# State sum ahead of y's low half on VectorE, rank products behind the output products on TensorE

## What was changed

On VectorE, in the mixed loop, the state sum of a chunk stands in front of the low half of its y. On TensorE the rank products (two of 24 columns each) stand behind the slot's output products, in slot 2 of groups 2 to 7 and in slot 7 of the last group. All waits stay with the work they belong to.

```diff
                             turn_rk(m)
                         for m in at(score_at, n):
                             scores(m)
-                    if f == 2 and 2 <= G < NG:
-                        pe.wait_ge(s_g0, n)
-                        rank(routes(first, G) - 2, *route_bank(first, G, n))
                     if G == NG - 1:
                         if f == 2:
                             turn_x2(n // FT - 1, TURN6)
                         if f == 4:
                             logit_sums(0, LOGIT6)
-                        if f == 7:
-                            rank(routes(first, G) - 1, *route_bank(first, G, n))
                         if f == 12:
                             turn_g(0, 0, 0)
                     if n >= lo + LAG or (not first and n >= LAG):
                         out_part(n - LAG)
+                    if f == 2 and 2 <= G < NG:
+                        pe.wait_ge(s_g0, n)
+                        rank(routes(first, G) - 2, *route_bank(first, G, n))
+                    if f == 7 and G == NG - 1:
+                        rank(routes(first, G) - 1, *route_bank(first, G, n))
...
                     if not first:
                         for m in at(sum_at, n - 1):
-                            y_lo(m)
                             if more(m):
                                 state_sum(m)
+                            y_lo(m)
```

## The program it belongs to

```python
# 1. recurrence, batch 4, heads 8, seq 768, head_dim 48
for t in range(S):
    cur = einsum('bhd,bhe->bhde', u[None] * k[t], v[t])
    y[t] = einsum('bhd,bhde->bhe', r[t], state + cur)
    state = w[t][..., None] * state + einsum('bhd,bhe->bhde', k[t], v[t])
# 2. dense MLP on the 3072 rows of 384: hidden size 2048, leaky slope 0.01
h = x @ w_in
x2 = maximum(0.01 * h, h) @ w_out
# 3. top-1 routed MLP, 8 experts, hidden size 1024
logits = normalized(x2) @ normalized(expert_emb).T / tau
e = argmax(logits); gate = softmax(logits)[e]
out = gate * (maximum(x2 @ w1[e], 0) @ w2[e])
```

## The kernel as it stood

| | before |
|---|---|
| time, median of 3 | 840.05 us (839.87 to 840.52) |
| time of the profiled execution | 839.8 us |
| its span | 838.0 us |
| TensorE matmul busy | 820.6 us (98%) |
| VectorE busy | 547.8 us (65%) |
| ScalarE busy | 439.9 us (52%) |
| GpSimd busy | 203.8 us (24%) |
| TensorE on the chain that ended last | 91% of the span |

### Profiler output for the unedited kernel

How to read it: one execution, slowest core, us unless ns; L and a number is a source line. 1 busy time by engine, 2 the same in 40 slices (tenths; PEclk the granted TensorE clock), 3 DMA queues, 4 the chain that set the end, 5 groups by cost and what they waited for, 6 DMA issues and landing times.

```text
span 838.0 us, 17878 instructions
## 1 busy us (share of the span) xinstructions
PE 820.6 (98%) x5709; PEld 770.7 (92%) x5709; DVE 547.8 (65%) x1296; ACT 439.9 (52%) x924; POOL 203.8 (24%) x286
## 2 busy tenths in 40 slices
PE   6999999999999999999999999999999999999996
PEld 5899999999999999999999999999989998898896
DVE  6888687678789688779778755636462512545463
ACT  5675464364464475465446435554563533565573
POOL 5511111121103012112112001312363323334423
PEclk9999999999999999999999999999999999999999
DMA  9991121264231221132110001514531512475382
GB/s 206 233 240 37 39 70 35 52 101 61 54 67 39 41 70 38 39 70 51 38 25 31 1 15 31 169 38 121 181 124 38 185 47 94 138 257 202 109 295 62
DMA packets 141289, 78.52 MB, mean 94 GB/s; under 512 B 111470, under 2 KB 129237, under 8 KB 141074
## 3 DMA queue, kind: packets, MB, share of 16 engines
q1 hardware_dynamic: 132386, 64.79, 30.2%
q0 software_dynamic: 4544, 10.85, 4.0%
q10 hardware_dynamic: 4272, 1.82, 1.0%
HBM read 112.90 MB, written 11.63 MB: 149 GB/s over the span
## 4 chain that ended last, share of the span: by engine, by line
PE 91%; ACT 2%; issue 2%; SPq 2%; DVE 1%; DMA 1%; POOL 0%; DVEq 0%; ACTq 0%; POOLq 0%
PE bank L1015 24%; PE bank L994 23%; PE bank L1067 13%; PE bank L1103 13%; PE bank L887 3%; PE bank L920 3%; PE bank L948 3%; PE bank L1084 3%; PE bank L943 2%; PE bank L928 1%; PE bank L1049 1%; PE bank L957 1%; SPq L439 1%; DMA stage<-in_moe_w_dram 1%; DMA wraw<-in_moe_w_in_dram 1%
## 5 line engine op out<-in xcount | busy, mean ns | idle before, releaser
L994 PE MATMUL bank<-xhl,WRh 128*128 128x384 f32 x768 | 218.3, 338 | 0.2 <-issue 0.2
L1360 ACT COPY gw<-bank 128x384 f32<-128x384 f32 x128 | 61.6, 481 | 158.7 <-PE bank L994 158.4
L994 PEld LDWEIGHTS bank<-xhl,WRh 128*128 128x128 f32 x768 | 141.2, 188 | 0.4 <-issue 0.4
L1015 PE MATMUL bank<-WRh,gh 128*128 128x384 f32 x384 | 136.4, 355 | 0.0
L994 PE MATMUL bank<-xhl,WRl 128*128 128x384 f32 x384 | 130.1, 339 | 0.0
L1015 PE MATMUL bank<-WRh,gl 128*128 128x384 f32 x384 | 129.7, 338 | 0.0
L1015 PE MATMUL bank<-WRl,gh 128*128 128x384 f32 x384 | 129.6, 337 | 0.0
L1663 DVE SCALAR_TENSOR_TENSOR gw<-gw 128x384 f32<-128x384 f32 x128 | 72.9, 570 | 62.1 <-ACT gw L1360 62.1
L1670 DVE TENSOR_TENSOR gl<-gw,gh 128x384 fp32r<-128x384 f32 x128 | 78.9, 616 | 47.2 <-ACT gh L1366 44.9
L1366 ACT CAST gh<-gw 128x384 fp32r<-128x384 f32 x128 | 65.4, 511 | 70.5 <-DVE gw L1663 58.2
L1838 DVE TENSOR_TENSOR hl<-bank,hh 128x512 fp32r<-128x512 f32 x56 | 36.1, 686 | 84.8 <-ACT hh L1401 84.5
(11 more groups left out here) (196 smaller groups left out, 1635.5 us busy)
## 6 DMA issues: line engine op xcount, KB each, us to landing
stage<-in_moe_w_dram SPq DMA_DIRECT2D x96, 768.0 KB
Wn<-in_w_dram SPq DMA_DIRECT2D x24, 192.0 KB, 2.7
Kn<-in_k_dram SPq DMA_DIRECT2D x24, 192.0 KB, 3.5
Vn<-in_v_dram SPq DMA_DIRECT2D x24, 192.0 KB, 3.1
x_moe<-x2s SPq DMA_DIRECT2D x24, 192.0 KB, 2.7
Rn<-in_r_dram SPq DMA_DIRECT2D x21, 192.0 KB, 3.4
wraw<-in_moe_w_out_dram SPq DMA_DIRECT2D x4, 768.0 KB, 7.3
eraw<-in_moe_w_dram SPq DMA_DIRECT2D x4, 768.0 KB, 8.8
```

Source lines behind the costliest of these rows:

```text
L994: mm = pe.matmul(bank[F_BANK[n % 2]][:, 0:GN], win(t_)[:, f // 4, k_, cols], xhl[G % 2][:, a, k_, :], start=(k_ == 0 and n_ == 0), stop=(k ...
L1015: mm = pe.matmul(bank[O_BANK[i]][:, 0:DM], a[:, z, cols], wout(t_)[:, f, :], start=(f == 0 and n_ == 0), stop=(f == FT - 1 and n_ == 2))
L1360: act.copy(gw[:, n % 2, :], bank[F_BANK[n % 2]][:, 0:GN]).then_inc(s_g0, 1)
```

## A guess before measuring

The prediction took TensorE, busy for 98% of the span, as the bound. Waits of 0.4 + 0.6 = 1.0 us off 840.05 us gave a forecast of 839.0 us, range 838.2 to 840.0 us.

## Measured

Change in run time: -0.19%.

The changed kernel took 838.5 us (median of 15 runs, 837.72 to 840.5); the kernel before took 840.18 us in the 15 runs beside it. The ratio is 0.9981, with a 95% interval of 0.9974 to 0.9988, or 1.0 to 2.2 us off.

A forecast was written before the change was run, and what follows sets the result against it.

The forecast's parts named there:

- TensorE bounds it, and a gap closed in its queue shortens the whole: Whole kernel: TensorE, busy 98% of the span, bounds it; the change is worth only idle time taken from its queue.
- State sum first is worth 0.4 us in slot 4: Slot 4: Rn transposes start some 0.6 us sooner, Kn transposes near 48.85 instead of 49.25; net gain about 0.4 us.
- In the later passes nobody waits for either, so the order is free: Passes after slot 4: nothing waits for the state sum or y's low half, so their order gains or costs nothing.
- The rank products' wait is worth 0.5 to 0.6 us: Rank products on TensorE: their wait for route_a's one-hot, 0.6 us in two places, should shrink by 0.5 to 0.6 us.
- The products' own time moves and stays, VectorE gets no new wait: Rank products keep their own time in the new place; VectorE reads the ranks one or two slots later without new waiting.
- The feared gap of 0.2 us between output and feature products at each of seven places: Strongest counter-case: 0.2 us opened around the moved rank products in 7 places costs 1.4 us, giving about 840.5 us; slower 0.03.

## Looking back

### Why the prediction was right in its direction and too small in its size

**The cause.** The kernel became 1.7 us faster (840.18 to 838.5 us) because TensorE, which bounds it, stopped waiting for VectorE at five of the mixed loop's 128 slots (8 groups of 16 slots; a slot is the feature and output products of one hidden tile): three times, in slots 4, 52 and 84, for a chunk's state sum Sx in front of the Rn transposes of the next chunk (0.44, 0.34 and 0.34 us) and twice, in slots 114 and 119, for the one-hot in front of the rank products of the last group (0.52 and 0.49 us), 2.1 us by the starts of its instructions. With the new orders put in at those five places alone the kernel took 838.19 us; with them everywhere except there it took 840.45 us, as before.

**TensorE bounds it, and a gap closed in its queue shortens the whole: right.** Its busy time hardly moved (820.6 to 820.4 us) while the span fell by 1.8 us. The rest of the 2.1 us is in stretches that the change does not touch: in the execution after, the first feature product came 0.16 us later, the routed part, up to the start of the last matmul, lasted 0.2 us longer, and what follows that matmul 0.1 us less. In single traces of four kernels with only parts of the change the first of these came 0.0 to 0.5 us later than in the kernel before, and the second was 0.6 us shorter to as long, in no order that fits their parts; I take them as scatter between executions, and their cause stays open.

**State sum first is worth 0.4 us in slot 4: right.** The Rn transposes were to start 0.6 us sooner and the Kn transposes, held by y's low half, about 0.4 us sooner. The wait for Sx fell from 0.98 to 0.38 us, and the slot shortened by 0.44 us.

**"In the later passes nobody waits for either, so the order is free": this step failed.** In slots 52 and 84 the Rn transposes waited for Sx too: they started 0.15 us behind its end, as in slot 4, and 0.34 us each could be won. With the state sum first alone, these two slots and slot 4 got shorter, no others, and the kernel took 839.39 us. The prediction took the list of matmul waits for complete. It reckons idle time from the end of the matmul ahead as the profile draws it, and these products are drawn 0.34 us long while they start every 0.17 to 0.18 us. A hold-up of about 0.3 us between two starts leaves 0.15 us of idle, and idle of that size did not reach the list. The row of the weight load showed it, as 0.44 us, under "issue". Why these two passes: both come behind the end of a batch. Chunks 12 and 18 start with no state, so their sums lack the 16 products with the carried state St (in slot 35, where they are done, drawn 1.09 us long), and TensorE reaches the transposes sooner; and from group 2 on VectorE has the ranking work of `route_b` (ranks to list positions) in front of y's low half. Group 1 has the first of these two and not the second, groups 2, 4 and 6 the second and not the first, and no slot of theirs changed. The rows of the kernel before give the sizes. In slot 20 (group 1) Sx was done 0.59 us before the transposes started and in slots 36, 68 and 100 (groups 2, 4 and 6) 0.85 us before; with 0.15 us of hand-over that leaves 0.44 and 0.70 us to spare. VectorE starts y's low half 0.76 us later into slot 52 than into slot 20, and the 16 products with St hold TensorE's queue for 1.02 us. 0.44 less 0.76 and 0.70 less 1.02 both give -0.32 us, an estimate of a wait of 0.32 us; it was 0.31 us (0.48 less the usual 0.17 us). So both are needed by the rows; no run took one away. Slot 4 has another cause for a late VectorE: a split of weights that takes 1.76 us (45.48 to 47.24 us before the change) stands ahead of y's low half; no run moved it.

**The rank products' wait is worth 0.5 to 0.6 us: the mechanism was right, the size about half of the true one.** The move freed 0.52 and 0.49 us in the last group. In front of the pair in slot 119 the matmul row showed 0.24 us of idle, but start to start it was 0.59 us where 0.17 us is usual, so the wait alone was 0.42 us. In slot 114 the row showed 0.34 us and the wait was 0.51 us. Held up, the pair also took longer to let the next product start, 0.46 and 0.44 us instead of 0.37 us: in slot 119 the weights of its first product were loaded from 526.38, with the product itself from 526.39, instead of 0.17 us ahead of it under the matmul before. The Trainium skill ("TensorE: Matmul & The Clock Gate", section "Architectural detail: the array is 16× 32×32, not 1× 128×128") says that TensorE's queue pulls weight loads ahead of matmuls in flight. The trace agrees: in slot 52 after, the load for the transposes starts at 248.28, beside the product of 248.27, and the first transpose only at 248.44. That the late load is the whole reason for the longer pair is read from these rows; no run parts the two.

**The products' own time moves and stays, VectorE gets no new wait: right.** In slot 2 of groups 2 to 6 the pair held the queue for 0.36 us before and after. The first product behind it takes 0.26 us instead of 0.18 us until its next one starts, and that product is now one of the next slot, so 0.08 us went from one slot to the next. VectorE began to read the ranks 0.21 us after the start of its instruction ahead, before and after, at all seven places. With the rank products moved alone the kernel took 839.56 us, all of it from the last group.

**The feared gap of 0.2 us between output and feature products at each of seven places did not open.** In groups 2 to 6 it was 0.00 to 0.02 us, and in the last group there was a gain.

In sum 1.0 us was forecast and 2.1 us of gaps were closed, 1.7 us of which stood in the median: 0.7 us from two waits that the list had not shown, and 0.4 us from a wait read off the wrong row. The forecast gave 87% to a change of under 0.2%; the measured one is 0.19%, with an interval from 0.12 to 0.26%, so it stands at that bound and not well inside it. The interval of the gain, 1.0 to 2.2 us, takes in the 2.1 us of gaps. The time, 838.5 us, lies in the stated range of 838.2 to 840.0 us. That is in part luck: with all of the 2.1 us in the median it would have been 838.05 us, just under the range.

### What to carry to other kernels

On a TensorE that is nearly full, measure a wait from the start of one matmul to the start of the next, less the usual spacing, and read the weight load's idle time beside it. The idle time of a matmul row leaves out about the difference between the drawn length and the spacing of the products ahead, and hides waits shorter than that: at the four places read here it was 0.16 to 0.18 us too short (slot 4: 0.98 us named, 1.14 us by the starts), and the weight load's was 0.12 to 0.15 us too long. Look for such waits not in one pass but in each kind of pass: those where the engine that waits has less to do, or the one that is awaited has more. Put first, on the engine that delivers, what is awaited first, and send behind a long block what waits for a late input and whose own result nobody needs soon.

### What was not expected

- A wait in an ordered queue costs more than its length. Held by a late one-hot, the two rank products (24 columns each) took 0.44 and 0.46 us instead of 0.37 us until the next product could start; held by a late Sx in slot 52, the Rn transposes took 0.47 instead of 0.44 us. In both the weight load then starts only 0.01 to 0.03 us ahead of its product instead of 0.16 to 0.17 us.
- Matmul rows overlap: products of 384 columns start every 0.17 to 0.18 us and are drawn 0.34 us long. The Trainium skill ("Perfetto Trace Analysis", section "Tensor Engine Instruction (MATMUL, LD_WEIGHTS)") says that the profiler estimates the end of a TensorE instruction rather than observing it. The rows fit that: in slot 52 the same wait was once a blank and once "0.15 <-DVE Sx", in two executions whose starts lay 0.48 us apart both times.
- From the first feature product to the last slot the program's slots repeat to 0.01 us: in the traces of all six kernels no slot that an edit did not touch differed by more from the kernel before. So a change of 0.3 us in one slot, far below the scatter of the whole (837.72 to 840.5 us), can be read from two traces.
